# Feed-forward products of a linear-attention kernel taken block-wise by Strassen's scheme, with the second weights' block sums made during attention

**Trace summary.** How to read it: one execution, slowest core, us unless ns; L and a number is a source line. 1 busy time by engine, 2 the same in 40 slices (tenths; PEclk the granted TensorE clock), 3 DMA queues, 4 the chain that set the end, 5 groups by cost and what they waited for, 6 DMA issues and landing times.

```text
span 1032.9 us, 17295 instructions
## 1 busy us (share of the span) xinstructions
PE 1026.4 (99%) x6642; PEld 1025.5 (99%) x6642; DVE 379.9 (37%) x599; ACT 360.4 (35%) x645; POOL 270.6 (26%) x247
## 2 busy tenths in 40 slices
PE   8999999999999999999999999999999999999998
PEld 8999999999999999999999999999999999999998
DVE  5777777754232332322423455121121121211211
ACT  2454445434232322322323445233232332322322
POOL 1444333222222222222222222212222222222221
PEclk9999999999999999999999999999999999999999
DMA  3333333212000000000000232000000000000000
GB/s 89 93 104 106 106 109 109 69 53 82 1 1 1 1 0 0 0 0 0 0 0 0 81 122 82 1 1 32 1 30 0 0 30 0 30 0 0 30 0 30
DMA packets 31303, 36.05 MB, mean 35 GB/s; under 512 B 19889, under 2 KB 23089, under 8 KB 31281
## 3 DMA queue, kind: packets, MB, share of 16 engines
q1 hardware_dynamic: 31120, 35.69, 10.9%
q10 hardware_dynamic: 160, 0.07, 0.0%
HBM read 31.03 MB, written 4.72 MB: 35 GB/s over the span
## 4 chain that ended last, share of the span: by engine, by line
PE 99%; DVE 0%; DMA 0%; ACTq 0%; issue 0%
PE h_ps L690 39%; PE out_ps L708 39%; PE kv_ps L614 7%; PE num_ps L639 6%; PE proj_ps L589 6%; PE qT_ps L626 2%; PE qT_ps L649 1%; DMA w_twice<-w_phi 0%; DVE u L454 0%; DVE row_max L446 0%; DVE xT L505 0%; DVE w_bd_lo L549 0%; ACTq L299 0%; DVE w_bd_hi L545 0%
## 5 line engine op out<-in xcount | busy, mean ns | idle before, releaser
L288 POOL TENSOR_TENSOR g_lo<-g_buf,g_hi 128x384 fp32r<-128x384 f32 x192 | 194.4, 1013 | 617.3 <-ACT g_hi L385 617.3
L708 PE MATMUL out_ps<-g_lo,w_hi_a 128*128 128x384 f32 x576 | 193.6, 336 | 0.0
L708 PE MATMUL out_ps<-g_hi,w_hi_a 128*128 128x384 f32 x576 | 193.5, 336 | 0.0
L708 PE MATMUL out_ps<-g_hi,w_lo_a 128*128 128x384 f32 x576 | 193.4, 336 | 0.0
L690 PE MATMUL h_ps<-x_lo,w_hi_a 128*128 128x384 f32 x576 | 193.3, 336 | 0.0
L690 PE MATMUL h_ps<-x_hi,w_lo_a 128*128 128x384 f32 x576 | 193.2, 335 | 0.0
L690 PE MATMUL h_ps<-x_hi,w_hi_a 128*128 128x384 f32 x576 | 192.6, 334 | 0.0
L537 DVE SCALAR_TENSOR_TENSOR g_buf<-t_buf,h_ps 128x384 f32<-128x384 f32 x96 | 53.2, 554 | 302.1 <-ACT t_buf L380 302.1
L385 ACT ACTIVATE g_hi<-g_buf 128x384 fp32r<-128x384 f32 x192 | 101.0, 526 | 131.7 <-DVE g_buf L530 68.4
L524 DVE TENSOR_SCALAR t_buf<-h_ps 128x384 f32<-128x384 f32 x96 | 53.5, 558 | 199.2 <-PE h_ps L690 199.2
L380 ACT ACTIVATE t_buf<-h_ps,half_col 128x384 f32<-128x384 f32 x96 | 55.8, 582 | 203.0 <-PE h_ps L690 202.4
(11 more groups left out here) (68 smaller groups left out, 1457.1 us busy)
## 6 DMA issues: line engine op xcount, KB each, us to landing
w_stage<-w_slots SPq DMA_DIRECT2D x32, 512.0 KB, 3.3
qk_raw<-qk SPq DMA_DIRECT2D x32, 288.0 KB, 4.2
v_ones<-v SPq DMA_DIRECT2D x32, 145.0 KB
out<-xT SPq DMA_DIRECT2D x5, 768.0 KB, 3.5
out<-xT SPq DMA_DIRECT2D x4, 192.0 KB, 2.0
w_twice<-w_phi ACTq DMA_DIRECT2D x2, 32.0 KB, 3.4
```

What stands on the lines that cost most here:

```text
L288: nc.gpsimd.tensor_tensor(g_lo[:, j % G_BUFS, :], g_buf[:, j % 2, :], g_hi[:, j % G_BUFS, :].bitcast(F32), ALU.subtract).then_inc(g_lo_ok, 1)
L708: last = nc.tensor.matmul(out_ps[:, k, 0:chunk], a[:, cols], b[:, j % G_BUFS, :], start=(j == 0 and i == 0), stop=(j == ff_tiles - 1 and i ...
```

**Old kernel.**

- median of three runs: 1034.8 us
- profiled execution: span: 1032.9 us
- three runs timed, not profiled: 1034.83, 1033.22, 1034.80 us
- TensorE busy: 1026.4 us (99%), 6642 matmuls
- VectorE / ScalarE / GpSimd busy: 379.9 / 360.4 / 270.6 us
- mean granted TensorE clock: 0.999
- moved by DMA: 36.05 MB
- chain that ended last: 99% TensorE
- its largest parts: `h_ps` L690 39%, `out_ps` L708 39%, attention about 22%

**Computes.**

```python
def phi(x):
    proj = np.einsum('bhsd,df->bhsf', x, w_phi)            # 64 -> 128
    proj = proj - np.max(np.abs(proj), axis=-1, keepdims=True)
    return np.concatenate([np.exp(proj), np.exp(-proj)], axis=-1)
q_p, k_p = phi(q), phi(k)
kv = np.einsum('bhsf,bhsd->bhfd', k_p, v)
num = np.einsum('bhsf,bhfd->bhsd', q_p, kv)
den = np.einsum('bhsf,bhf->bhs', q_p, np.sum(k_p, axis=2))[..., None] + 1e-06
x = (num / den).transpose(0, 2, 1, 3).reshape(2304, 512)
h = x @ w_in1                                              # 512 -> 2048
x = np.where(h > 0, h, np.exp(np.minimum(h, 0)) - 1) @ w_out1   # 2048 -> 512
h = x @ w_in2
out = (h * np.clip(h + 3, 0, 6) / 6) @ w_out2
```

**Patch.** Each feed-forward product is cut into 2 x 2 blocks in all three of its dimensions, and the four output blocks are made from seven block products (the variant of Strassen's scheme with chained sums) in place of eight. There are three groups of 768 tokens per layer, so six steps. In a step the 28 block products of `up` (four quads of hidden tiles, seven products each, for two tiles x of 128) all come before the 28 of `down`; the hidden activations of a step stay in SBUF. Matmuls per step: 336 of `up` and 336 of `down`, 128 x 384 each as before, 4032 in all where there were 4608.

Sums of weight blocks for `up` are made on VectorE anew in each step from raw weights that are loaded again. The seven operands of a `down` unit (16 units, 512 KB raw each) are made in attention, one unit per pair of heads: loaded, four sums on VectorE, high part on ScalarE, low part on GpSimd, then all seven high and low parts stored to a tensor in device memory. In the feed-forward stage they are streamed into a ring of seven slots, 512 KB per 12 matmuls. `cr` and `hl` have one buffer each.

```diff
+    w_scr = nc.dram_tensor("w_scr", (n_units, P, 7, 512), F32, kind="Internal").ap()
-        w_hi_a = sb("w_hi_a", [P, ATTN_SLOTS, slot_cols], F32R)   # and w_lo_a, w_hi_b, w_lo_b
+        ring = sb("ring", [P, RING, 2, 2, 256], F32R)
+        w_raw = sb("w_raw", [P, 2, 4, 512])
+            cr = sb("cr", [P, 8, 256])
+            hl = sb("hl", [P, 7, 2, 256], F32R)
...
@@ block.sync
+            def load_unit(i):
+                if used(i):
+                    sp.wait_ge(cr_lo, i)
+                sp.dma_start(cr[:, 0:4, :], w_dn[i] ...).then_inc(cr_in, 16)
+            def keep_unit(i):
+                sp.wait_ge(cr_lo, i + 1)
+                sp.dma_start(w_scr[i] ..., hl[:, :, :, :] ...).then_inc(cr_kept, 16)
...
-            with sp.Fori(2, ATTN_SLOTS + 1) as p:
+            with sp.Fori(2, n_pairs) as p:
                 load_qk(p)
                 load_v(p)
-                sp.wait_ge(w_lo_attn, p - 1)
-                load_slot(p - 1)
+                keep_unit(p - 2)
+                load_unit(p - 1)
...
+            for s in range(STEPS):
+                ... load_raw of the coming quads ...
+                for kappa in range(KP_STEP):
+                    if kappa < RING:
+                        sp.wait_ge(up_ok, up_n(s, QUADS - 1, kappa, 1))
+                    else:
+                        sp.wait_ge(dn_ok, s * KP_STEP + kappa - RING + 1)
+                    sp.dma_start(ring[:, kappa % RING] ..., w_scr[unit:unit + 2, :, DOWN_W[j], :] ...)
...
@@ block.gpsimd
+            def unit_lo(i):
+                pool.wait_ge(cr_hi, i + 1)
+                nc.gpsimd.tensor_tensor(hl[:, :, 1, :], cr[:, 1:8, :], hl[:, :, 0, :].bitcast(F32), ALU.subtract
+                                        ).then_inc(cr_lo, 1)
+            with pool.Fori(2, last_pair) as p:
                 split_lo(p + 1, 0)
                 split_lo(p + 1, 1)
+                unit_lo(p - 1)
...
@@ block.scalar
+            def unit_hi(i):
+                act.wait_ge(cr_sum, 4 * (i + 1))
+                if used(i):
+                    act.wait_ge(cr_kept, 16 * i)
+                nc.scalar.activation(hl[:, :, 0, :], cr[:, 1:8, :], ACT.Copy).then_inc(cr_hi, 1)
+                # in pair p: after keep_xT(p - 1), unit_hi(p - 1)
...
@@ block.vector
+            def unit_sums(i):
+                dve.wait_ge(cr_in, 16 * (i + 1))
+                # four tensor_tensor of 128 x 256, two of them waiting for the one before
             def pair(p, first=False, final=False):
                 subtract_max(p, 0)
                 if not first:
                     normalise(p - 1)
                 if not final:
                     split_hi(p + 1, 0)
+                if not first:
+                    unit_sums(p - 1)
                 subtract_max(p, 1)
                 if not final:
                     split_hi(p + 1, 1)
                 keep_kv(p)
...
+                    # one quad of up, per step s and quad q
+                    if q > 0:
+                        clip(s, q - 1, 1, 0)        # 128 x 768, layer 1 alone
+                    if ahead:
+                        weight_sums_a(gq + 1)       # two of 128 x 512
+                    if q > 0:
+                        curve(s, q - 1, 1, 0)       # 128 x 768
+                        clip(s, q - 1, 1, 1)
+                    if ahead:
+                        weight_sums_b(gq + 1)
+                    if q > 0:
+                        curve(s, q - 1, 1, 1)
+                    take_c11(s, q, 0)               # psum + sbuf, 128 x 384
+                    take_c11(s, q, 1)
+                    take_c22(s, q, 0)
+                    clip(s, q, 0, 0)
+                    take_c22(s, q, 1)
+                    curve(s, q, 0, 0)
+                    clip(s, q, 0, 1)
+                    take_c12(s, q, 0)
+                    take_c12(s, q, 1)
+                    curve(s, q, 0, 1)
...
@@ block.tensor
-            def feed_forward(g, ahead=0):
-                ...
+            for s in range(STEPS):
+                for q in range(QUADS):
+                    for which in range(7):
+                        up(s, q, which, 0)
+                        up(s, q, which, 1)
+                for kappa in range(KP_STEP):
+                    down(s, kappa)
```

More of the change, by code:

```diff
@@ L20, with build @@
 WARM_UP = 10
[L21 to L24, removed]
+N = 384
+N_SC = 3
+STEPS = 2 * N_SC
+QUADS = 4
+PAIRS = 8
+RING = 7
+UP_STEP = 14 * QUADS
+KP_STEP = 7 * 4
+DVE_LO = KP_STEP // 3
+POOL_LO = KP_STEP - DVE_LO
+P1, P5, P6, P2, P7, P3, P4 = range(7)
+D3, D2, D7, D1, D5, D6, D4 = range(7)
+DOWN_W = {D3: 6, D2: 1, D7: 5, D1: 0, D5: 3, D6: 4, D4: 2}
+G11, G22, G12, G21 = range(4)
+X_ORDER = (P1, P2, P3, P7, P5, P6, P4)
 def used(count):
     return not isinstance(count, int) or count > 0
-def build(nc, qk, v, w_phi, w_slots, out):
+def build(nc, qk, v, w_phi, w_up, w_dn, out):
     n_pairs, _, _, seq = qk.shape
@@ new lines, in build @@
+        cr_kept = sem("cr_kept")
+        ring_in = [sem(f"ring_in{i}") for i in range(RING)]
+        raw_in = [sem(f"raw_in{i}") for i in range(2)]
+        sum_ok = sem("sum_ok")
+        w_hi_ok = sem("w_hi_ok")
+        w_lo_ok = sem("w_lo_ok")
+        xt_ok = sem("xt_ok")
+        xo_hi_ok = sem("xo_hi_ok")
+        xo_lo_ok = sem("xo_lo_ok")
+        up_ok = sem("up_ok")
+        s1_ok = sem("s1_ok")
+        v_ok = sem("v_ok")
+        u2_ok = sem("u2_ok")
+        c11_ok = sem("c11_ok")
@@ new lines, in x_block, with up_n, bank_b, bank_a @@
+        def x_block(s, half, n):
+            at = (s % N_SC) * 2 * N + n * N
+            return xT_v[:, 2 * half:2 * half + 2, at:at + N]
+        def up_n(s, q, product, x):
+            at = x * 7 + product if s == 0 and q == 0 else 2 * product + x
+            return s * UP_STEP + q * 14 + at + 1
+        def bank_b(q, x):
+            return 1 - x if q % 2 == 0 else 6 + x
+        def bank_a(x):
+            return 3 + x
+        def bank_c(x):
+            return 2 + 3 * x
+        def bank_down(j):
+            return 3 if j % 2 == 0 else 0
@@ L214, in _ @@
             load_v(1)
-            load_slot(0)
-            with sp.Fori(2, ATTN_SLOTS + 1) as p:
+            load_unit(0)
+            with sp.Fori(2, n_pairs) as p:
                 load_qk(p)
                 load_v(p)
-                sp.wait_ge(w_lo_attn, p - 1)
-                load_slot(p - 1)
[L221 to L228, removed]
@@ L239, in _ @@
[L239 to L244, removed]
+                keep_unit(p - 2)
+                load_unit(p - 1)
+            load_raw(0)
@@ new lines, in _ @@
+            load_raw(1)
+            keep_unit(n_units - 2)
+            load_unit(n_units - 1)
+            keep_unit(n_units - 1)
+            out_v = out.rearrange("(k p) t -> p k t", p=P)
+            for s in range(STEPS):
+                for q in range(2, QUADS + 2):
+                    if s * QUADS + q < STEPS * QUADS:
+                        load_raw(s * QUADS + q)
+                for kappa in range(KP_STEP):
+                    j, kp = kappa // 4, kappa % 4
+                    if s % N_SC == 0 and kappa == 0:
+                        sp.wait_ge(cr_kept, 16 * n_units)
+                    if kappa < RING:
+                        sp.wait_ge(up_ok, up_n(s, QUADS - 1, kappa, 1))
+                    else:
+                        sp.wait_ge(dn_ok, s * KP_STEP + kappa - RING + 1)
+                    unit = s // N_SC * PAIRS + 2 * kp
+                    sp.dma_start(ring[:, kappa % RING, :, :, :].rearrange("p x h n -> p x (h n)").bitcast(F32),
+                                 w_scr[unit:unit + 2, :, DOWN_W[j], :].rearrange("u p n -> p u n")
+                                 ).then_inc(ring_in[kappa % RING], 16)
+                if s >= N_SC:
+                    at = (s - N_SC) * 2 * N
+                    for done, half, n in ((1, 0, 0), (4, 0, 1), (6, 1, 1), (7, 1, 0)):
+                        sp.wait_ge(y_dve, s * 7 + done)
+                        rows, cols = slice(2 * half, 2 * half + 2), slice(at + n * N, at + n * N + N)
+                        sp.dma_start(out_v[:, rows, cols], xT_v[:, rows, cols]).then_inc(stored, 16)
@@ L269, in _, with weights_lo @@
+            def weights_lo(gq, product):
+                pool.wait_ge(w_hi_ok, gq * 7 + product + 1)
+                slot = ring[:, product, :, :, :]
+                nc.gpsimd.tensor_tensor(slot[:, :, 1, :], up_source(gq, product), slot[:, :, 0, :].bitcast(F32),
+                                        ALU.subtract).then_inc(w_lo_ok, 1)
             split_lo(1, 0)
             split_lo(1, 1)
[L271 to L274, removed]
@@ L275, in _ @@
-            with pool.Fori(ATTN_SLOTS + 1, last_pair) as p:
+            split_lo(2, 0)
+            split_lo(2, 1)
+            unit_lo(0)
+            with pool.Fori(2, last_pair) as p:
                 split_lo(p + 1, 0)
                 split_lo(p + 1, 1)
[L280 to L283, removed]
@@ L286, in lo_tile @@
[L286 to L293, removed]
```

(137 more changed lines are left out.)

651 lines of the change are left out of this document (412 added, 239 removed).

**Forecast.** The prediction took TensorE to bound the kernel everywhere; 1034.8 - 100 (matmuls taken out) + 88 (attention) + 15 (layer 1 and step-edge stalls) gave about 1038 us, range 975 to 1090.

**After the run.** Change in run time: +15.8%.

The changed kernel takes 1197.4 us (median of four runs, 1195.35 to 1200.59) against 1034.7 us: 1.158 times the time before, 95% interval 1.156 to 1.160. The profiled execution has a span of 1196.9 us, 164 us more than before.

A forecast was written before the change was run, and what follows sets the result against it.

The forecast's parts named there:

- The direction: Whole kernel: predicted slower than before, with chances of 0.42 faster, 0.05 within 0.2%, 0.53 slower.
- the forecast's terms (-100, +88, +15): Microseconds added to 1034.8: feed-forward matmuls taken out, time given back in attention, stalls in layer 1 and at step edges.
- The saving of 100 us: Feed-forward stage: 576 of 4608 matmuls taken out save 100 us if TensorE stays fed.
- The chain through attention: Attention: low part, store, loads and k's operations form one chain of 20 us per pair, 6.7 above TensorE's.
- The way out that it named: Attention: loads overtake the store or are fast enough, so attention costs only about 20 us more; time near 970 us.
- The term for attention: Attention: 6.7 us per pair over some 13 pairs, about 88 us given back.
- The step that failed: Feed-forward stage: VectorE's work nearly fills a layer-1 quad's 14.6 us of TensorE time; 15 us of stalls, step edges included.
- the streamed weights: Feed-forward stage: 512 KB per 12 matmuls, 2.1 us, against 1.3 by the stores' slope, so the ring should hold.
- the worse case: Attention: a lower granted clock in TensorE's new gaps would put the time above 1080 us.

**Why the kernel became slower, and where the forecast of 1038 us failed.**

The forecast was a little slower, 1038 us; the kernel came out at 1197.4 us against 1034.7. The direction was right and the size was not, and the direction owes something to luck: the forecast's terms (-100, +88, +15) nearly cancel, and it gave "slower" 0.53. The changed kernel has one eighth fewer feed-forward matmuls, but it no longer feeds TensorE: 118 us are lost before the first feed-forward matmul and 151 us after it, against 100 us saved. The first loss is in the main a loop of 21 us per pair through the store of the weights' block sums, which the next loads queue behind. Of the second, 114 us stand in the second half steps. (A half step is one of twelve groups of 336 matmuls: first halves are the products into the hidden layer, second halves those out of it.) There VectorE's list of block sums, lengthened by waits for GpSimd, comes to 57 to 60.5 us beside 58.4 us of matmuls (35 us in the last, which loses least), so that what TensorE is to multiply next comes late.

- **The saving of 100 us was right.** It was reckoned as 576 matmuls at 0.174 us. Twelve half steps of 336 matmuls would take 58.4 us each, 700 us in all. In the first halves of the second layer they did take 58.2 to 58.3 us. With the work around them left out (one weight unit made instead of sixteen, GpSimd's low parts 96 columns wide, no operands made for the next step) the whole kernel took 973.8 us.
- **The chain through attention was right in its mechanism and nearly in its size.** The forecast: SyncE waits for a unit's low part, then issues a 1792 KB store ahead of the next loads; k lands 8.3 us later; casts, sums, subtraction and two low parts close the loop in 20 us per pair. Measured: k is cast 9.0 us after the low part, and the loop takes 21.0 us; before, a pair took 13.4. Its parts were less exact than its sum: the four sums of a unit took 2.9 us for 1.5, since one of them waits for GpSimd (1.62 us where the others take 0.42), the cast of q 0.45 for 0.9, and the unit's low part 4.0 us for 3.9. The forecast says that it took the last at the rate of 576 elements in 1.42 us, but that rate gives 4.4 us. The way out that it named, loads that overtake the store, didn't come about. With the loads issued ahead of the store, and nothing else changed, the kernel took 1135.1 us, 62 less. The Trainium skill, DMA: Bandwidth & Descriptors, section Queues, rings and completion order, says that each DMA engine takes a ring's descriptors in ring order; the trace agrees, with k landing 7.2 us after its issue behind the store, where it landed after 4.2 us before and does so again with the loads first.
- **The term for attention was too small, 88 us for 118.** With one unit made in place of sixteen the first feed-forward matmul starts at 236.9 us instead of 341.2, so the work on the units (the sixteen blocks of second weights made in attention) costs 104 us there: the loop is 1 us longer than forecast, and from pair 9 on, where VectorE also makes the first products' operands, 21.5 to 21.9 us from one cast of k to the next. Another 14 us, not in the forecast, stay without units, 12 of them in the last pair: VectorE stands 9.0 us before the sums of the first layer's raw weights, whose 1 MB load was issued too late (14.6 us with all units).
- **The step that failed is the one on the feed-forward stage: "I estimate 15 us of stalls there and at step edges". It was 151 us.** The stalls were looked for in the first halves of layer 1, where VectorE has 65 instructions in a half step. Those in steps 1 and 2 lost 4.4 us each. The second halves, with 51 longer instructions, lost 22, 22, 22, 21, 19 and 7 us, 114 in all, and the very first half step 29, of which 18 go away with the units. For the second halves the forecast had checked only the streamed weights, and these were indeed not the limit (landing after 4.6 us, with seven slots of 2.1 us each; the gaps nearly vanish at the same traffic).
- **What starves TensorE in the second halves is VectorE's in-order list together with GpSimd.** VectorE makes the block sums of the activations, a third of their low parts, the sums of the outputs and, between them, eleven operations for the next step. Its sums on 768 columns take 0.95 us alone but up to 2.6 us when both operands are in SBUF and GpSimd is already at work, so 51 instructions take 60.5 us. With GpSimd's low parts cut to 96 columns the same 51 take 44.9 us and the gaps fall from 22 to 7 us per half step (kernel 1122.0 us). Without the next step's operands they fall to 11 us (1146.7 us). With both cuts and one unit they are 2.6 us up to step 4 (973.8 us), so no further limit of that size is hidden behind these. The forecast has no wait of VectorE for GpSimd in it, though the kernel before already showed one, a cast of 1.53 us beside others of 0.46 (the first line is GpSimd at work, to 155.10 us):

```profile
152.75 2.35 POOL L265 TENSOR_TENSOR w_lo_a<-w_stage,w_hi_a 128x1024 f32 x1 [0.31 <-ACT w_hi_a L335]
153.88 1.53 DVE L431 CAST qk_hi<-qk_raw 128x576 fp32r<-128x576 f32 x1
```

- **How much is the hold itself.** With GpSimd's low parts cut to 96 columns, and behind each a GpSimd instruction whose result nobody awaits, the gaps are 14 us if it lasts 1.7 us in the mean (1153.2 us) and 9 us if it is two of 0.7 us (1127.7 us). GpSimd's low parts come equally late in both (1.2 and 1.1 us after the high part), so 5 of the 15 us that the narrow low parts took away are VectorE being held by longer instructions (7 against the run without such pieces, whose low parts come 0.5 us sooner); the rest is the late low part or its still longer instruction, and which of the two stays open. The Trainium skill, SBUF — State Buffer, section SBUF: two separate sides, says that a GpSimd instruction that reads SBUF and a VectorE one with two SBUF inputs, or in a two-port mode, take a shared pair of ports as an exclusive lock for a whole instruction, whichever starts first. The trace agrees: sums that read PSUM keep their 0.94 us beside a working GpSimd, and so do sums on SBUF that start before GpSimd's instruction.

A lower clock in attention's gaps, named as the worse case, did come (a granted clock of 0.80 to 0.87 over attention, with TensorE at the lower level of 1.2 GHz for about 7 us of each pair), but it isn't the cause: the closed chain holds no TensorE work, and the loop is as long as its other parts add up to (9.0 us from the low part's end to the cast of k, 12.0 us from there to the next low part's end). In the second half steps it adds some: of 22.3 us of gaps, 4.0 are matmuls at the lower level.

**What to carry to other kernels.**

When TensorE runs at 99%, work that is moved off it lands on engines that were idle only on average: lay out the lists of the other engines per stage and add them up with the durations that they have beside one another, not alone. A wait in the list of the engine that issues transfers, followed by a large store, is a hidden edge from the end of that store's production to every load behind it; put loads first. Fewer matmuls pay only if the engine that makes the sums keeps up in every stage: here seven products for eight saved 100 us and asked VectorE for 470 us more of busy time (850.1 against 379.9), of which an estimated 190 us are waits for GpSimd inside the durations (each duration against the shortest of its form, in both traces). With VectorE at 60.5 us beside 58.4 us of matmuls TensorE lost 22 us; with VectorE at 44.9 us it lost 7.

**What the runs showed of the hardware that was not expected.**

- A VectorE operation with both operands in SBUF waits for a GpSimd instruction that is under way, and the wait is inside its recorded duration: for 768 columns 0.95 us becomes up to 2.6 us beside GpSimd's 768 columns and 4.74 us beside its 1792 (the lines below), and in attention a 256-column sum of 0.42 us becomes 1.62 us. One with an operand in PSUM is not touched (0.55 us for 384 columns in both cases).

```profile
224.57 4.74 DVE L735 TENSOR_TENSOR w_sum<-xT 128x768 f32<-128x768 f32 x1
223.78 4.72 POOL L360 TENSOR_TENSOR hl<-cr,hl 128x1792 fp32r<-128x1792 f32 x1
```

- Operations with one operand, in SBUF, wait too: layer 1's clip of 768 columns takes 0.56 us alone and up to 1.99 us beside GpSimd, the cast of 576 columns 0.46 us and up to 1.85 us in the kernel before.
- The price follows the length of GpSimd's instruction, not its busy share: at 42 us of GpSimd work in 67 us VectorE's 51 instructions take 49.0 us if the pieces are 0.7 us long; at 48 us in 72 us they take 56.8 us if the pieces are 1.7 us long, and at 44 us in 81 us, with GpSimd's low parts of 2.2 us, 60.5 us.
- GpSimd is held in turn: its low part of 768 columns takes 1.82 us undisturbed and 2.17 us in the mean.
